# Linear attention and two MoE layers on one core: r moved to the keys' step, a first pass by pairs of steps, padded loads and another warm-up

**Profiler page.** How to read it: one execution, slowest core, us unless ns; L and a number is a source line. 1 busy time by engine, 2 the same in 40 slices (tenths; PEclk the granted TensorE clock), 3 DMA queues, 4 the chain that set the end, 5 groups by cost and what they waited for, 6 DMA issues and landing times.

```text
span 936.2 us, 17543 instructions
## 1 busy us (share of the span) xinstructions
PE 920.8 (98%) x7062; PEld 772.3 (82%) x7062; DVE 530.8 (57%) x754; ACT 359.8 (38%) x784; POOL 293.7 (31%) x246
## 2 busy tenths in 40 slices
PE   6999999999999999999999999999999999999998
PEld 6889878888888888888888888888888888888887
DVE  6898876667666766314774553463463373363332
ACT  3556554344444355336463223223223223223212
POOL 4789644544444444334351011011011001101000
PEclk8999999999999999999999999999999999999999
DMA  9775442233323231014221010010000001000000
GB/s 245 237 198 130 117 118 72 61 92 86 89 59 101 67 92 51 21 39 132 82 71 63 1 35 34 1 34 34 0 34 34 1 14 55 0 1 34 1 1 34
DMA packets 32944, 60.20 MB, mean 64 GB/s; under 512 B 6112, under 2 KB 19936, under 8 KB 32864
## 3 DMA queue, kind: packets, MB, share of 16 engines
q1 hardware_dynamic: 27152, 50.89, 19.0%
q10 hardware_dynamic: 5712, 8.20, 3.0%
HBM read 47.46 MB, written 9.44 MB: 61 GB/s over the span
## 4 chain that ended last, share of the span: by engine, by line
PE 90%; DVE 4%; ACT 2%; issue 1%; DMA 1%; POOL 0%; SPq 0%; DVEq 0%; ACTq 0%; POOLq 0%
PE acc L1055 34%; PE bank L1039 12%; PE bank L1041 11%; PE bank L1040 11%; PE pair L1041 5%; PE pair L1039 5%; PE pair L1040 5%; PE pair L1108 1%; DVE cum L704 1%; DVE ki L716 1%; PE pair L1137 1%; PE pair L1166 1%; PE acc L1089 1%; ACT att L501 1%; PE bank L1129 1%
## 5 line engine op out<-in xcount | busy, mean ns | idle before, releaser
L1055 PE MATMUL acc<-gs,w_dn 128*128 128x512 f32 (+1 forms) x1512 | 357.0, 382 | 0.0
L1055 PEld LDWEIGHTS acc<-gs,w_dn 128*128 128x128 f32 x1512 | 273.1, 188 | 53.8
L932 POOL TENSOR_TENSOR gs<-act_g,gs 128x512 fp32r<-128x512 f32 (+1 forms) x96 | 119.4, 1243 | 210.1 <-ACT gs L541 209.8
L1039 PE MATMUL bank<-xs,w_up 128*128 128x512 f32 (+1 forms) x480 | 180.8, 377 | 3.0 <-DMA xs<-y 1.4
L1040 PE MATMUL bank<-xs,w_up 128*128 128x512 f32 (+1 forms) x480 | 177.2, 369 | 0.0
L1041 PE MATMUL bank<-xs,w_up 128*128 128x512 f32 (+1 forms) x480 | 177.1, 369 | 0.0
L786 DVE SCALAR_TENSOR_TENSOR act_g<-act_u,bank 128x512 f32<-128x512 f32 (+1 forms) x112 | 67.5, 602 | 132.3 <-ACT act_u L533 131.6
L854 DVE TENSOR_TENSOR act_u<-act_u,bank 128x512 f32<-128x512 f32 x72 | 49.5, 687 | 146.9 <-ACT act_u L603 146.9
L533 ACT ACTIVATE act_u<-bank,half 128x512 f32<-128x512 f32 (+1 forms) x112 | 69.8, 623 | 134.1 <-PE bank L1041 133.9
L1039 PEld LDWEIGHTS bank<-xs,w_up 128*128 128x128 f32 x480 | 91.0, 190 | 20.4 <-DVE state L747 2.4
L607 ACT ACTIVATE gs<-act_g 128x512 fp32r<-128x512 f32 x72 | 45.5, 632 | 155.9 <-DVE act_g L860 155.9
(11 more groups left out here) (119 smaller groups left out, 1107.7 us busy)
## 6 DMA issues: line engine op xcount, KB each, us to landing
rkn<-in_rkN SPq DMA_DIRECT2D x22, 384.0 KB, 4.0
rkt<-in_rkT SPq DMA_DIRECT2D x44, 192.0 KB, 3.6
val<-in_valN SPq DMA_DIRECT2D x22, 256.0 KB, 3.0
dec<-in_decT SPq DMA_DIRECT2D x48, 97.5 KB, 2.3
x<-x_dram SPq DMA_DIRECT2D x6, 768.0 KB, 4.2
x_dram<-xo SPq DMA_DIRECT2D x5, 768.0 KB, 4.2
out<-xo SPq DMA_DIRECT2D x5, 768.0 KB, 3.3
raw_dn<-in_w_out SPq DMA_DIRECT2D x14, 192.0 KB, 5.0
```

The source lines that it names most:

```text
L932: pool.tensor_tensor(gs[:, f % GRING, 1, tok], act_g[:, f % 2, tok], gs[:, f % GRING, 0, tok].bitcast(F32), ALU.subtract).then_inc(s_glo, 1)
L1039: pe.matmul(dst, w_hi, x_hi, start=first, stop=False)
L1055: last = pe.matmul(ps_o[m][:, tok], w[:, wp, m * P:(m + 1) * P], gs[:, f % GRING, xp, tok], start=f == 0 and a == 0, stop=f == nf - 1 and ...
```

**Starting point.**

- Time, median of three: 935.38 us
- The profiled execution: time, span: 937.9 us, 936.2 us
- PE busy: 920.8 us (98%)
- DVE, ACT, POOL busy: 530.8, 359.8, 293.7 us (57%, 38%, 31%)
- Mean granted clock of TensorE: 0.993
- HBM read, written: 47.46 MB, 9.44 MB
- Chain that ended last, by engine: PE 90%, DVE 4%, ACT 2%, issue 1%, DMA 1%

**Reference program.**

```python
# attention, for every batch entry and head (B=4, H=8, S=768, D=48):
for t in range(S):
    y[t] = r[t] @ (state + outer(u * k[t], v[t]))
    state = w[t][:, None] * state + outer(k[t], v[t])
# x is y as 3072 tokens x 384
h = x @ w_in                      # 384 -> 2048
x = (h * clip(h + 3, 0, 6) / 6) @ w_out
xn = x / sqrt(mean(x * x) + 1e-6) * rms_g
g = xn @ w_gate                   # 384 -> 1536
out = (silu(g) * (xn @ w_val)) @ w_out2
```

**Patch.** GpSimd's `prep_r` moves from PREP to INV1, where TensorE transposes the keys; ahead of the first pass it comes before `rk_mul` for pair 1. The first pass now uses the phase table of the other passes without its first five entries (MEET 1 at step 5 instead of 4, and so on), and runs `up`, `up`, `down`, `down`. The second and third pass begin with a `down` of the pass before them. The sums of groups 1 to 3 go to the other bank. The rows 48 to 63 of the first two groups' decays and r, k come with the load, padded on the host, instead of from memsets that the loads waited for. The fillers are more, and many of them small.

```diff
-            return ps_o[2] if g == 0 else ps_h[g < B]
+            return ps_o[2] if g == 0 else ps_h[0]
...
+        def rows_of(g, j):
+            return HI2 if g < 2 and j == 0 else D
...
-        half_a = {4: [(MEET, 1)], 6: [(PREP, 1)], 7: [(INV1, 1), (INV2, 1)],
-                  8: [(MEET, 2)], 9: [(PREP, 2)], 10: [(INV1, 2)], 11: [(INV2, 2)],
-                  12: [(MEET, 3)], 13: [(PREP, 3)], 14: [(INV1, 3)]}
+        half_a = cycles(0)
+        for s in (0, 1, 2, 3, 4):
+            del half_a[s]
...
@@ SyncE, load_dec; the same for r and k on ScalarE @@
-                    if g < 2 and j == 0:
-                        sp.wait_ge(oned[g], 1)
-                    sp.dma_start(dec[HI2 * j:HI2 * j + D, slot(g), :, :, :], decT[g // SETS, g % SETS, j])
+                    n = rows_of(g, j)
+                    sp.dma_start(dec[HI2 * j:HI2 * j + n, slot(g), :, :, :], decT[g // SETS, g % SETS, j, 0:n])
...
@@ VectorE @@
-            for q in range(2):
-                dve.memset(dec[32:HI2, q, :, :, :], 1.0).then_inc(oned[q], 1)
...
@@ GpSimd @@
-                if phase == PREP and g + 2 < GROUPS:
+                if phase == INV1 and g + 2 < GROUPS:
                     prep_r(g + 2)
...
-            for q in range(2):
-                pool.memset(rkt[32:HI2, q, :, :, :, :], 0.0).then_inc(zeroed[q], 1)
-                pool.wait_ge(zeroed[q], 1)
...
             rk_mul(0)
             prep_r(0)
+            prep_r(1)
             rk_mul(1)
-            prep_r(1)
...
@@ TensorE; step() is up() and the attention phases of one step @@
+            def first_pass():
+                for f in range(0, NF1, 2):
+                    step(0, f, 0, half_a)
+                    step(0, f + 1, 0, half_a)
+                    if f == 2:
+                        sums_read(pe, 0)
+                    if f >= 2:
+                        down(0, f - 2)
+                        down(0, f - 1)
+            def run1(e, par, steps, norm=None):
+                for f in range(NF1):
+                    if f == 0 and e < 3:
+                        down(e - 1, NF1 - 2)
+                    step(e, f, par, steps)
                     if f >= 2:
                         down(e, f - 2)
-                    elif e:
+                    elif f == 1 or e >= 3:
                         down(e - 1, NF1 - 2 + f)
...
-            busy(18)
+            for _ in range(12):
+                busy(1)
+                busy(3, 32, 32)
             bonuses(0)
+            busy(2)
             pe.wait_ge(const, NCONST)
             scores(0)
             keys(0)
             bonuses(1)
+            busy(1)
             pe.wait_ge(s_bonus, PLACED)
             sums(0)
-            busy(3)
+            busy(6)
             scores(1)
...
-            run1(0, 0, half_a)
+            first_pass()
```

More of the change, by code:

```diff
@@ L167, in sum_bank @@
                 return ps_c
-            return ps_o[2] if g == 0 else ps_h[g < B]
-        zeroed = [sem(f"zeroed{i}") for i in range(2)]
-        oned = [sem(f"oned{i}") for i in range(2)]
+            return ps_o[2] if g == 0 else ps_h[0]
         s_val0, s_val3, s_rkt, p_bn, s_half, s_last = (sem(n) for n in ("s_val0", "s_val3", "s_rkt", "p_bn", "s_half", "s_last"))
@@ L344, in load_dec @@
                 for j in (1, 0):
-                    if g < 2 and j == 0:
-                        sp.wait_ge(oned[g], 1)
-                    sp.dma_start(dec[HI2 * j:HI2 * j + D, slot(g), :, :, :], decT[g // SETS, g % SETS, j]).then_inc(ldD[slot(g)], 16)
+                    n = rows_of(g, j)
+                    sp.dma_start(dec[HI2 * j:HI2 * j + n, slot(g), :, :, :], decT[g // SETS, g % SETS, j, 0:n]).then_inc(ldD[slot(g)], 16)
             def load_rk(g):
@@ L355, in load_rk @@
                 for j in (1, 0):
-                    sp.dma_start(rkt[HI2 * j:HI2 * j + D, slot(g), :, :, :, :], rkT[g // SETS, g % SETS, j]).then_inc(ldR[slot(g)], 16)
+                    sp.dma_start(rkt[HI2 * j:HI2 * j + D, slot(g), :, :, :, :], rkT[g // SETS, g % SETS, j, 0:D]).then_inc(ldR[slot(g)], 16)
             def load_val(g):
@@ L442, in _ @@
                         attention(phase, g, 0)
+            for phase, g in half_a[NF1 - 1]:
+                attention(phase, g, 0)
             run1(1, cycles(1), 1)
@@ L633, in _ @@
                 for j in (1, 0):
-                    if j == 0:
-                        act.wait_ge(zeroed[g], 1)
-                    act.dma_start(rkt[HI2 * j:HI2 * j + D, g, :, :, :, :], rkT[0, g, j]).then_inc(ldR[g], 16)
+                    n = rows_of(g, j)
+                    act.dma_start(rkt[HI2 * j:HI2 * j + n, g, :, :, :, :], rkT[0, g, j, 0:n]).then_inc(ldR[g], 16)
             act.dma_start(u_h[0:DP, :, :, :], u_heads).then_inc(ldH, 16)
@@ L1197, in meet, with step @@
                     across(g)
+            def step(e, f, par, steps):
+                for phase, g in steps.get(f - 1, ()):
+                    if phase == MEET and has_state(g):
+                        sums_read(pe, g)
+                up(e, f, par)
+                for phase, g in steps.get(f, ()):
+                    if phase == MEET:
+                        meet(e, f, g)
+                    if phase == INV1 and has_state(g + 1):
+                        keys(g + 1)
+            def first_pass():
[7 more added lines that the diff above has]
+                        down(0, f - 1)
             def run1(e, par, steps, norm=None):
                 for f in range(NF1):
[L1202 to L1212, removed]
+                    if f == 0 and e < 3:
+                        down(e - 1, NF1 - 2)
+                    step(e, f, par, steps)
                     if f >= 2:
                         down(e, f - 2)
-                    elif e:
+                    elif f == 1 or e >= 3:
                         down(e - 1, NF1 - 2 + f)
@@ L1248, in down2, with busy @@
                 out_of_hidden(f, NF2, w_dn[:, f]).then_inc(p_dn2, 1)
-            def busy(n):
+            def busy(n, rows=P, cols=P):
                 for _ in range(n):
-                    pe.matmul(ps_o[0][:, 0:P], ones[:, :].bitcast(F32), ones[:, :].bitcast(F32), start=True, stop=True)
+                    pe.matmul(ps_o[0][0:rows, 0:cols], ones[:, 0:rows].bitcast(F32), ones[:, 0:cols].bitcast(F32), start=True, stop=True)
             pe.wait_ge(s_ones, 1)
-            busy(18)
+            for _ in range(12):
+                busy(1)
+                busy(3, 32, 32)
             bonuses(0)
+            busy(2)
             pe.wait_ge(const, NCONST)
@@ L1290, in chunks_transposed, with rows_padded @@
         return np.ascontiguousarray(x)
+    def rows_padded(x, value):
+        return np.pad(x, ((0, 0),) * 3 + ((0, HI2 - D),) + ((0, 0),) * (x.ndim - 4), constant_values=value)
     def swapped(heads):
@@ L1329 @@
     arrays = {
-        "decT": np.pad(chunks_transposed(inputs["w"]), ((0, 0),) * 6 + ((1, 0),)).reshape(NT, SETS, 2, D, PAIRS * PB * T1),
-        "rkT": np.stack([chunks_transposed(inputs[n]) for n in "rk"], axis=4).reshape(NT, SETS, 2, D, 2 * PAIRS * PB * T),
+        "decT": np.pad(rows_padded(chunks_transposed(inputs["w"]), 1.0), ((0, 0),) * 6 + ((1, 0),)).reshape(NT, SETS, 2, HI2, PAIRS * PB * T1),
+        "rkT": rows_padded(np.stack([chunks_transposed(inputs[n]) for n in "rk"], axis=4), 0.0).reshape(NT, SETS, 2, HI2, 2 * PAIRS * PB * T),
         "valN": np.pad(chunks_natural(inputs["v"]), ((0, 0),) * 5 + ((0, HI2 - D),)).reshape(NT, SETS, C, H * HI2),
```

**Outcome.** New time over old: 1.0149, so slower.

The changed kernel takes 949.52 us (median of four runs, 948.21 to 951.30) against 935.22 us before (four runs, 934.98 to 937.36). The ratio is 1.0149, with a 95% interval of 1.0127 to 1.0171: 14 us slower, where 4.6 us faster was forecast.

The account below looks back on a forecast made before the run. TensorE, busy without gaps behind the first 120 us, was taken as the bound, so only that start counted: 935.4 - 2.4 + 0.5 - 0.6 - 1.0 - 1.1 = 930.8 us, 8 times in 10 within 927.8 to 934.2.

Parts of the forecast that it names:

- denser filler: Before the first pass: keeps TensorE at 2.4 GHz instead of 1.2 between 16 and 28 us, gaining 2.4 us.
- later second scores: Start: the moved product, bonuses and six fillers put the second scores about 1 us later; net cost 0.5 us.
- the start: Stretch ahead of the first pass: 2.4 us gained by the clock, 0.5 us lost by the later product.
- The slower case: Clock falls anyway, second scores 2 us later, later r holds up first-pass scores, only last down pays: about 937.0 us; slower 0.05.
- the later r: Second pass: r moved away from VectorE's scan, 0.25 us for each of four groups, gaining 1.0 us.
- The product of pair 1 behind its r: Start: VectorE's k runs alone, 0.70 instead of 1.41 us, but second scores come about 1 us later; net +0.5 us.
- The meets on odd steps: First pass: two downs cover the state update that the next up waits for; 0.6 of 1.0 us goes.
- the doubled order itself: First pass: two ups then two downs, claimed to be worth nothing beyond the meets' 0.6 us.
- The second pass: Scan takes 2.23 us beside GpSimd, 1.16 alone, delaying up's gate; moving r gains 0.25 us per group, 1.0.
- The `down` ahead of the third pass: Before the third pass's first up: one down fills 1.1 of the 1.4 us wait for the moved rows.
- The steady part: Behind the first 120 us: TensorE busy without gaps, so the change cannot move the end there; zero.

Follow-up runs that it names:

- the second set: Second of three sets of follow-up kernels, each with runs of the kernel before beside it on the same chip; the kernel before's median there was 937.79 us.

**Why the prediction was wrong.**

The change was forecast to bring 4.6 us and cost 14. Two causes were shown, and a third hides under the first.

**The main cause is the filler ahead of the first bonuses, which never got the clock up.** The prediction held that denser filler would keep TensorE at 2.4 GHz and took 2.4 us for it, against "about 1 us" for later second scores. That is the step that failed, and by its sign: the start was to gain 1.9 us net and came 5.5 us later. Twelve rounds of one large and three small matmuls on ones ran for 14.31 us without a pause, all at the lower clock. They moved the first bonuses from 10.2 to 16.1 us, the second scores from 17.2 to 25.8 and the first `up` of the first pass from 24.65 to 30.14. The clock rose at 27.50 us, 0.4 us ahead of where it rose in the kernel before (27.88), and the full clock that the kernel before had from 7.4 to 14.2 us was gone. What shows the level is the same operation at both: the scores of a group take 0.69 us at 2.4 GHz, and took 1.13 at 18 and at 26 us.

The price comes from two kernels that have r's step undone and the product of r and k of pair 1 made early. The one with the long filler stands at 1.0099 times the kernel before, the one with the short at 1.0016: 7.8 us, give or take 3.4. With that product late, the short filler was worth only 2.6 us, since the product then holds up the same start. Filler and product together are 7.0 us (1.0091 against 1.0016).

The prediction never added up the fillers either. The 18 large ones of the kernel before took 6.23 us, 0.35 each. At full clock, half of 14.31 us at best, the new ones would have ended at about 9.0 us, ahead of the first bonuses; that is an estimate, and no run had this filler at full clock. By the Trainium skill (TensorE: Matmul & The Clock Gate, section "What's actually happening") the throttled level is the default and activity releases it. The trace agrees on the default and on the 18 large matmuls, whose records got shorter 4 us after the first; 14.31 us of the mixed filler did not release it. That it was the small ones that kept it low is likely and was not tested alone. The slower case that the prediction named had "the clock falls all the same", and that is what came; it priced it at 937.0 us.

**The second cause is r's place, 5.4 us.** The prediction let the later r gain 1.0 us in the second pass, and named "the later r holds up scores in the first pass" only as part of a case of 937.0 us. That case had the right way and the wrong size. In the first pass each step of GpSimd begins with a weight piece that waits for ScalarE, and in INV1 ScalarE first does its own phase, which waits for VectorE's scan. GpSimd stood still for 3.8 us, scores waited 2.6 us for r twice, and behind the first of these gaps TensorE ran at half clock from 54.8 to 61.6 us. With r back in PREP the kernel stood at 1.0091 instead of 1.0149, and with the short filler the same edit gave 5.6 us (1.0063 instead of 1.0123). With r left in INV1 but made ahead of the weight piece it stood at 1.0084: not the step costs, but what r queues behind.

**The product of pair 1 behind its r was priced from the wrong side.** I saw that it lets VectorE's k run alone, and it does: 0.69 instead of 1.41 us. By the Trainium skill (GPSIMD Engine Reference, section "1. Specifications") GpSimd shares its SBUF interfaces with VectorE, with contention for instructions of two SBUF inputs; the trace agrees, k and scan were faster wherever GpSimd was idle. But r of pair 1 waits for the scan of group 1, and the product, now behind it, holds up the bonuses, by 2.5 us with the short filler. With short fillers, putting it first took the kernel from 1.0063 to 1.0016, 4.4 us. In the profiles the second scores came 1.1 us earlier, a pause of 2.4 us inside the first group's outputs was gone, and TensorE had its full clock from 19.4 us on, where without it the clock was at half again from 23.8 to 30.6; how the pause hangs on the product stays open. With the long filler the same exchange brought nothing (1.0091 and 1.0099).

**The meets on odd steps** were given 0.6 of the 1.0 us in which `up` waited for the state. The term was read without the place of the waits: all three (at 88.1, 100.8 and 113.1 us) lie in the second pass, which the moved meets don't touch. With r back in PREP the waits were 1.0 us again. That "the doubled order itself is worth nothing more" is not settled: single steps took 3.2 us off the kernel with fillers and r undone, with intervals that touch. And the kernel with r, fillers and product undone, but pairs of steps kept, started its first pass 2.0 us ahead of the kernel before and then took 2.5 us longer to the third. The prediction had no term for that.

**The second pass** was given 1.0 us for VectorE's faster scan. From the scores of group 5 to the third pass the changed kernel takes 47.06 us and the one with r back in PREP 47.58, so 0.5 us came; the scans were faster only where GpSimd had no weight pieces left, and scores waited 1.1 us for r twice.

**The `down` ahead of the third pass** was to fill 1.1 of a wait of 1.4 us. It did so wherever the last of the moved rows' transfers took 1.84 or 1.85 us, as it does in the kernel before: in all six kernels with the short filler the wait was 0.3 us. In the four with the long filler that transfer took 2.31 to 2.85 us, and the wait came to 0.8 to 1.3, 1.2 in the changed kernel. In each of these four a 16 KB transfer of the instruction queue started 0.2 to 0.3 us ahead of it, and in none of the six. The link is likely and was not tested.

**The padded loads** had no term in the sum and no run of their own. The first scan waits for the decays, and it started at 6.24 us where before it started at 5.47, so nothing of them shows as a gain.

**The steady part** was put at zero, rightly: from the third pass's first `up` to the end the two kernels differ by 1.1 us, and that is the one `down` that moved ahead of it.

**What to carry to other kernels.**

Count what a warm-up filler takes, from a row of the same instruction, and place its end against the first real work on that engine. Check the clock by the duration of one and the same matmul, and not by the granted clock alone: here the column read 1.00 over 25 us of half speed. When TensorE is busy without a gap in filler and its neighbours idle, the filler is the bottleneck. Before an operation is moved to a later slot of an in-order engine, look at what it will queue behind and what that waits for; its own inputs say nothing of it. And where two causes delay the same start, undoing one shows only the difference: measure all four corners before pricing either.

**What the runs showed of the hardware that was not expected.**

A filler can be busy without a pause and leave the clock where it is. Two stretches of the filler of before (groups by form, TensorE, 3.3 to 7.3 and 7.5 to 9.5 us; form, count of records, busy us, mean ns of one; a record over an edge counts), and the new one over its first 17 us:

```profile
L1253 PE MATMUL acc<-ones 128*128 128x128 f32 x19 | 4.3, 425 | 3.3 <-DVE ones L873 3.3
```

```profile
L1253 PE MATMUL acc<-ones 128*128 128x128 f32 x19 | 2.4, 286 | 0.0
```

```profile
L1267 PE MATMUL acc<-ones 128*128 128x128 f32 x24 | 9.6, 502 | 1.8 <-DVE ones L874 1.8
L1267 PE MATMUL acc<-ones 128*32 128x32 f32 x72 | 6.4, 245 | 0.0
```

Large matmuls alone went from 425 to 286 ns for a record, 4 us after the first of them. Each matmul has two records. In the mixed filler the large ones stay long to the end, and a round of one large and three small takes 14.31 / 12 = 1.19 us from first to last.

The small ones are cheap, but the mix is not. By the starts of the records at the lower clock, a large matmul among large ones takes 0.43 us, and in a round 0.73; the three small ones take 0.46 together, and their records start 0.053 us apart. By the Trainium skill (TensorE: Matmul & The Clock Gate, section "Wait — 56ns, not 53.3ns?") small matmuls have a floor of about 25 ns from start to start. These records lie above it, at the lower clock; no run here has them at the full one.

The mean granted clock goes with the time of one and the same kernel: beside the second set, the executions of the kernel before with 0.991 to 0.995 took 936.9 to 939.7 us, apart from one of 0.995 at 935.4, and those at 0.996 or above took 934.7 to 936.1. That is some 3 us, as much as several of the parts told apart above, and it is a likely reason why the medians of before differ between the sets.
